# The fifth of seven copies of turned probabilities moves from VectorE to ScalarE

**Profile.** One profiled execution on the slowest core, in us unless ns is written; L12 is line 12 of the kernel. 1 busy time (PEld: TensorE's weight loads), 2 busy tenths in 40 slices (PEclk: granted clock), 3 DMA queues, 4 the chain that ended last, 5 costly groups with the idle time before them and its releaser, 6 DMA issues.

```text
span 304.0 us, 7107 instructions
## 1 busy us (share of the span) xinstructions
PE 295.7 (97%) x2741; PEld 247.6 (81%) x2741; DVE 211.0 (69%) x575; ACT 154.9 (51%) x348; POOL 136.7 (45%) x155
## 2 busy tenths in 40 slices
PE   7998999999999999999999999999999999999993
PEld 6675677667667988887999998999989898996872
DVE  4998888978876467897885557855785559782420
ACT  1887768768777244655561444345344546601110
POOL 5787998999799100463782003003212334020031
PEclk9999999999999999999999999999999999999999
DMA  8999888972457500000000408651015019339970
GB/s 164 157 202 227 219 131 195 214 150 98 154 143 187 173 2 2 0 2 2 0 2 0 80 0 293 263 91 28 0 25 88 8 17 382 156 117 394 403 285 7
DMA packets 75047, 38.47 MB, mean 127 GB/s; under 512 B 66008, under 2 KB 66016, under 8 KB 73988
## 3 DMA queue, kind: packets, MB, share of 16 engines
q1 hardware_dynamic: 72340, 36.74, 45.1%
q10 hardware_dynamic: 2416, 0.59, 1.0%
q0 software_dynamic: 256, 0.67, 0.6%
HBM read 32.66 MB, written 5.39 MB: 125 GB/s over the span
## 4 chain that ended last, share of the span: by engine, by line
PE 94%; ACT 2%; DVE 1%; issue 1%; POOL 1%; POOLq 0%; DVEq 0%
PE bank_a L1864 18%; PE bank_b L1864 17%; PE bank_out L1821 5%; PE bank_b L1924 4%; PE bank_pt L1924 4%; PE bank_pt L1776 4%; PE bank_b L1724 3%; PE bank_a L1724 3%; PE bank_a L2111 2%; PE bank_a L2101 2%; PE bank_out L1897 2%; PE bank_b L2101 2%; PE bank_b L2111 2%; PE bank_out L2210 2%; PE bank_out L1989 1%; PE bank_out L1818 1%
## 5 line engine op out<-in xcount | busy, mean ns | idle before, releaser
L728 POOL TENSOR_SCALAR prob<-prob,rl,gate_loc 128x512 f32<-128x512 f32 (+3 forms) x64 | 41.6, 668 | 7.1 <-DVE rl L1253 7.0
L1864 PE MATMUL bank_a<-x_hi,win_hi 128*128 128x288 f32 x128 | 39.3, 307 | 0.0
L1864 PE MATMUL bank_b<-x_hi,win_hi 128*128 128x288 f32 x128 | 38.2, 298 | 0.0
L1864 PE MATMUL bank_b<-x_lo,win_hi 128*128 128x288 f32 x128 | 38.0, 297 | 0.0
L1864 PE MATMUL bank_b<-x_hi,win_lo 128*128 128x288 f32 x128 | 38.0, 297 | 0.0
L1864 PE MATMUL bank_a<-x_hi,win_lo 128*128 128x288 f32 x128 | 38.0, 297 | 0.0
L1864 PE MATMUL bank_a<-x_lo,win_hi 128*128 128x288 f32 x128 | 38.0, 297 | 0.0
L991 ACT ACTIVATE g_raw<-bank_a,biases 128x576 f32<-128x576 f32 x16 | 11.9, 743 | 49.5 <-DVE sq L1337 49.5
L917 ACT ACTIVATE prob<-prob,negmax 128x512 f32<-128x512 f32 (+3 forms) x64 | 35.0, 549 | 0.0
L757 POOL TENSOR_TENSOR x_lo<-xT,x_hi 128x1152 fp32r<-128x1152 f32 x4 | 10.6, 2660 | 50.5 <-ACT x_hi L936 50.5
L812 POOL TENSOR_TENSOR w_lo<-w_sb,w_hi 128x512 fp32r<-128x512 f32 x8 | 11.4, 1429 | 48.2 <-ACT w_hi L1034 48.2
(11 more groups left out here) (336 smaller groups left out, 789.5 us busy)
## 6 DMA issues: line engine op xcount, KB each, us to landing
w_sb<-in_moe_w_dram SPq DMA_DIRECT2D x6, 2048.0 KB, 11.9
win_raw<-in_moe_w_in_dram SPq DMA_DIRECT2D x4, 1024.0 KB, 6.0
wout<-in_moe_w_out_dram SPq DMA_DIRECT2D x4, 1024.0 KB, 6.0
win_raw<-in_moe_w_in_dram SPq DMA_DIRECT2D x1, 4096.0 KB, 13.6
out_dram<-zero_row SPq DMA_DIRECT2D x8, 288.0 KB
x_d<-x_rows SPq DMA_DIRECT2D x32, 72.0 KB, 2.1
v_sb<-in_v_dram SPq DMA_DIRECT2D x16, 128.0 KB, 2.6
qn<-in_q_dram SPq DMA_DIRECT2D x24, 72.0 KB, 5.5
```

The lines of the kernel that those rows point to most:

```text
L728: pool.tensor_scalar(prob[u][:, h, :], prob[u][:, h, :], rl[:, c:c + 1], gate_loc[:, 2 * j + h:2 * j + h + 1], ALU.mult, ALU.mult).then_in ...
L1864: last = pe.matmul(h_bank(d)[:, t, :], w[:, m, f:f + P], x[c % 2][:, m, :], start=(m == 0 and n == 0), stop=(m == KT - 1 and n == 2))
```

**Timings so far.**

| | before |
|---|---|
| time, median of 3 runs (range) | 305.71 us (304.77 to 305.8) |
| the profiled execution's own time | 305.79 us |
| its span in the trace | 304.0 us |
| PE busy | 295.7 us (97%) |
| DVE busy | 211.0 us (69%) |
| ACT busy | 154.9 us (51%) |
| POOL busy | 136.7 us (45%) |
| chain that ended last | PE 94%, ACT 2%, DVE 1% |

**Task.**

```python
scores = scale * np.matmul(q, k.transpose(0, 1, 3, 2))
scores = np.where(causal, -1000000000.0, scores)
scores = scores - scores.max(-1, keepdims=True)
a = np.exp(scores)
a /= a.sum(-1, keepdims=True) + 1e-09
local = np.matmul(a, v)
...
mem_out = mem_ret / mem_norm
return (g * mem_out + (1 - g) * local).astype(np.float32)
```

**Patch.** Group 4 holds the two heads of tile 1. Its copy is taken out of VectorE's list, between its copies of groups 3 and 5, and put into ScalarE's list, behind the exponentials of tile 3 and ahead of those of tile 2. The shape and the addresses of the copy stay as they are. The semaphore numbers that TensorE waits on follow, and TensorE's wait ahead of the values is for the copies of groups 4 and 5 instead of 2 and 5. It is done in all eight rounds that copy.

```diff
-        NPA = 3
-        NPV = NPT - NPA
+        ACT_TURNS, DVE_TURNS = (0, 1, 2, 4), (3, 5, 6)
+        NPA, NPV = len(ACT_TURNS), len(DVE_TURNS)
...
-                act.activation(turned(3 - g // 2, g % 2), pt_tiles(j, g), ACT.Copy).then_inc(s_pta, 1)
+                if g == 4:
+                    dst, src = both_turned(2, P, P), bank_pt[pt_index(j, g) % 2][:, :].rearrange("p (h c w) -> p h c w", h=2, w=P)
+                else:
+                    dst, src = turned(3 - g // 2, g % 2), pt_tiles(j, g)
+                act.activation(dst, src, ACT.Copy).then_inc(s_pta, 1)
...
                 if r > 0:
-                    for g in range(NPA):
+                    for g in range(3):
                         copy_pt(r - 1, g)
...
                 if r < NPAIR:
                     exp_s(r, 3)
+                if r > 0:
+                    copy_pt(r - 1, 4)
+                if r < NPAIR:
...
-                if g == NPA and j > 0:
+                if g == DVE_TURNS[0] and j > 0:
                     dve.wait_ge(s_pv, j)
...
-                elif g == 4:
-                    last = dve.tensor_copy(both_turned(2, P, P), src[:, :].rearrange("p (h c w) -> p h c w", h=2, w=P))
...
-                copy_pt(j, 4)
                 copy_pt(j, 5)
...
-                copied(j, 2)
+                copied(j, 4)
                 copied(j, 5)
...
-                if g < NPA:
-                    pe.wait_ge(s_pta, NPA * j + g + 1)
+                if g in ACT_TURNS:
+                    pe.wait_ge(s_pta, NPA * j + ACT_TURNS.index(g) + 1)
                 else:
-                    pe.wait_ge(s_ptv, NPV * j + g - NPA + 1)
+                    pe.wait_ge(s_ptv, NPV * j + DVE_TURNS.index(g) + 1)
```

More of the change, by code:

```diff
@@ L439, in turned, with both_turned @@
             return probT[:, h, u * P:u * P + NFULL * KSTEP].rearrange("p (c w) -> p c w", w=KSTEP)[:, 0:u + 1, 0:P]
+        def both_turned(c, q0, n):
+            return probT[:, :, q0:q0 + NFULL * KSTEP].rearrange("p h (c w) -> p h c w", w=KSTEP)[:, :, 0:c, 0:n]
         def pt_tiles(j, g):
@@ L1206, in row_max @@
                                              accum_out=negmax[:, c:c + 1]).then_inc(s_mx, 1)
-            def both_turned(c, q0, n):
-                return probT[:, :, q0:q0 + NFULL * KSTEP].rearrange("p h (c w) -> p h c w", w=KSTEP)[:, :, 0:c, 0:n]
             def copy_pt(j, g):
@@ L2067, in _ @@
             pe.wait_ge(s_const, 12)
-            copied(NPAIR - 1, 2)
+            copied(NPAIR - 1, 4)
             copied(NPAIR - 1, 6)
```

**Predicted.** TensorE is almost always busy, but a loop through TensorE, VectorE and ScalarE was taken to set rounds 2 to 6. Five passes of 0.5 us plus 0.2 us for round 7: 305.7 + 2.7 = 308.4 us, range 307.0 to 309.4.

**After the run.** New time over old: 1.0108, so slower.

| | before | after |
|---|---|---|
| time, median of 6 runs (range) | 305.24 us (304.39 to 305.80) | 308.49 us (307.73 to 309.15) |
| span of the profiled execution | 304.0 us | 306.2 us |
| busy, PE / DVE / ACT | 295.7 / 211.0 / 154.9 us | 295.5 / 206.3 / 158.6 us |

The ratio of after to before is 1.0108, 95% interval 1.0081 to 1.0134: the change costs 2.5 to 4.1 us of 305.24.

What follows compares the result with a forecast made beforehand.

Steps and rivals of the forecast that it cites:

- a loop that already set the length of the rounds: Attention rounds 2 to 6: a loop through TensorE, VectorE and ScalarE sets the round's length, 11.57 us.
- five passes of the loop cost 0.5 us each: Into rounds 2 to 6: ScalarE's added copy delays TensorE's scores of tile 2 by 0.5 us each, 2.5 us together.
- VectorE's relief brings nothing back: VectorE in the rounds: the 0.69 us taken from it returns nothing, since it afterwards waits for ScalarE anyway.
- The prediction's rival: VectorE's row maxima, 0.69 us earlier, shorten ScalarE's run through unmarked waits, giving 305.7 us; a time within 0.5% got 0.12.
- The addition for round 7, 0.2 us: Round 7 of the attention, with no transposes and some slack: 0.2 us more loss, an estimate.
- the move adds no wait of its own: Group 4's copy on ScalarE: its bank is full before ScalarE gets there, so no wait is added.

**Why the prediction was right, and which term of it was too small.**

**What decided it.** The change is 1.1% slower because ScalarE's 0.47 us copy went into a loop that already set the length of the rounds (one pair of heads is taken up per round), though by only 0.11 us over TensorE's own work (with a Relu of 0.57 us moved out of it, the kernel before took 11.46 us a round instead of 11.57). TensorE's scores of tile 2 wait for the memory term that VectorE scales; VectorE gets to that only after ScalarE's guard on the sums (the small constant added to each row's sum of exponentials); ScalarE gets to the guard in one run without a gap from its copy of group 2; and that copy waits for TensorE's turning, which follows the scores of tile 2. In the trace a round grew from 11.57 to 12.05 us, by 0.48 us, and ScalarE's run from the copy of group 2 to the start of the guard grew from 6.98 to 7.45 us, by 0.47 us; the rest of the loop took 4.59 us before and 4.60 us after. When 0.57 us of other work (the Relu of the next pair's queries) was moved out of that run into ScalarE's idle time, the changed kernel's rounds fell to 11.62 us and its excess over the kernel before fell from 1.08% to 0.34%, with group 4 still copied by ScalarE. When the kernel before was given a copy of 0.52 us in the same place that nothing used, its rounds grew to 12.10 us and its time by 0.75%. So neither the bank's new owner nor VectorE's shorter list is needed to explain the rounds.

**That five passes of the loop cost 0.5 us each: right.** The prediction counted a pass of the loop into each of rounds 2 to 6. From the tile 2 scores of round 1 to those of round 6 the kernel after takes 62.07 us and the kernel before 59.66: 2.41 us, against 2.5 forecast. In the first of the five passes it had the place wrong: into round 2 the wait of TensorE for the scaled memory term is the same (2.17 us before and after), and the half microsecond shows ahead of the last values of round 1, where TensorE's wait for VectorE's copy of group 6 grew from 0.87 to 1.46 us; ahead of that copy VectorE had waited 1.54 us for ScalarE's first guard, 0.44 us before. The delay comes from the same copy in ScalarE's list, by another way.

**That VectorE's relief brings nothing back: right.** The prediction's rival was that VectorE, earlier by 0.69 us, would shorten ScalarE's run through waits that the trace does not mark; the run grew by the whole 0.47 us of the copy instead. VectorE lost a copy of 0.69 us and gained a wait of 0.55 us for ScalarE at the reciprocal that follows. With VectorE's copy left in and ScalarE burdened by 0.52 us the round grew by 0.53 us; with VectorE's copy taken out and ScalarE burdened by 0.47 us it grew by 0.48 us. Busy shares point the other way, VectorE 69% and ScalarE 51% before. The Trainium skill, "Perfetto Trace Analysis", section "Identifying the Most-Contended Engine", tells to find the bottleneck by occupancy and to optimize that engine first; used between these two engines it points to VectorE, and there this case's measurement disagrees: relief of VectorE shortened nothing, and 0.47 us more on the less busy ScalarE lengthened each round by 0.48 us. The same page's "Optimization Strategy", which tells to look for the gap and for what ends it, agrees: the 0.67 us wait on the memory term was the row to follow.

**The addition for round 7, 0.2 us: too small, and at the wrong place.** The prediction added 0.2 us for round 7, where the loop reaches TensorE's wait for the memory term without the transposes; the estimate was worked out from no row. From the tile 2 scores of round 6 to the next layer the loss is 22.38 - 21.87 = 0.51 us, and none of it arises at the memory term of round 7, for which TensorE waits 0.27 us after and 0.29 us before. The prediction held that the move adds no wait of its own, and overlooked that in round 6 ScalarE also makes a 1.05 us copy for the next layer (x_hi), ahead of the exponentials, so that the copy of group 4 comes late enough for TensorE to wait 0.44 us for it before turning group 6. With the x_hi copy put behind group 4's, in one run, that wait went and the stretch fell to 22.07 us. The 0.20 us that stayed arise at the memory term of round 7, with a wait of 0.76 us: a cost of the forecast kind and size is there, but in the changed kernel the longer wait hides it.

**The sum.** 2.41 + 0.51 = 2.92 us in the attention by the traces, 308.49 - 305.24 = 3.25 us by the medians, 2.7 forecast. The interval of the ratio allows 2.5 to 4.1 us, so the 0.3 us between the traces and the medians are not told apart from scatter. That the forecast time, 308.4 us, lies within 0.1 us of the measured median is in part luck: it started from 305.71 us, where the six runs before gave 305.24, and its increase was smaller than the measured one by about as much.

**What to carry to other kernels.**

Ask of an engine not how busy it is but whether its work between the release it waits for and the release it gives has a gap; if it has none and the receiver waits, what is added there is paid once a round (here 0.47 us of copy cost 0.48 us, and 0.52 us cost 0.53 us). Idle time outside that run is another matter: a Relu of 0.57 us, put into the 2.12 us that ScalarE waited ahead of its run, lengthened nothing. Work that only has to be done sometime in the round (here a Relu) belongs in the idle time ahead of the run, and how much moving it wins ends where the next limit begins: 0.43 us a round with the loop in front, 0.11 us with TensorE close behind. A round that does something extra, such as the copy for the next stage here, needs its own line in the sum.

**What the runs showed of the hardware.**

In rounds 2 to 5 a ScalarE copy of 128x512 fp32 took 0.47 to 0.48 us from its start to the next start with the source in PSUM (0.58 us long), and 0.52 us with the source in SBUF (0.62 us long); in rounds 1 and 7 the copy from PSUM took 0.49 to 0.50 us (0.60 us long). The Trainium skill, "ScalarE: Activation LUTs", section "What ACT_TABLE_LOAD costs", gives 186 ns + 0.833 ns per element for an instruction with immediate scale and bias and about 93 ns of overlap between neighbours, an estimate by that page of 613 ns and 520 ns for 512 elements; the copy from SBUF agrees with it at 0.62 and 0.52 us, and the copy from PSUM was 0.02 to 0.05 us shorter. The two copies also write in different layouts, so that the source is the reason is not shown.
